# Attention chunks in a chained kernel: GpSimd makes the next unit's products first, then scales k, then writes the next unit's diagonal

### Which function is being tuned?

```python
for t in range(S):
    kt, vt, rt = (k[:, :, t], v[:, :, t], r[:, :, t])
    cur = np.einsum('bhd,bhe->bhde', u[None] * kt, vt)
    y[:, :, t] = np.einsum('bhd,bhde->bhe', rt, state + cur)
    state = w[None, :, :, None] * state + np.einsum('bhd,bhe->bhde', kt, vt)
```

### Which lines change?

GpSimd's loop turns each unit's three pieces of work around. Two pieces are for the next unit now, so the diagonal of unit 1 is written ahead of the loop. On SyncE a copy of the register that holds the older expert's end is made through a maximum with zero; the value is the same.

```diff
-            num, last_end, older_end = (sp.alloc_register(name) for name in ("num", "last_end", "older_end"))
+            num, last_end, older_end, free_at = (sp.alloc_register(name) for name in ("num", "last_end", "older_end", "free_at"))
...
                 n = sp.snap(num, min_val=1, max_val=2 * E)
-                free = sp.snap(older_end, min_val=0, max_val=NSLOT)
+                sp.reg_alu(free_at, older_end, 0, ALU.max)
+                free = sp.snap(free_at, min_val=0, max_val=NSLOT)
...
             scale_k(0)
+            diagonal(1)
             for n in range(1, NU):
-                diagonal(n)
+                if n + 1 < NU:
+                    products(n + 1)
                 if n < NU - 2:
                     scale_k(n)
                 if n + 1 < NU:
-                    products(n + 1)
+                    diagonal(n + 1)
```

### Where does the old version spend its time?

The page is one execution under the profiler, slowest core; times in us unless marked ns, Lnnn a source line. Parts: engine busy times, 40 slices in busy tenths (PEclk is TensorE's granted clock), DMA queues, the critical chain, the costliest instruction groups (busy, mean ns, idle before and its releaser), DMA issues.

```text
span 383.7 us, 10322 instructions
## 1 busy us (share of the span) xinstructions
PE 361.3 (94%) x3278; PEld 351.6 (92%) x3279; DVE 205.2 (53%) x537; ACT 136.9 (36%) x285; POOL 164.3 (43%) x291
## 2 busy tenths in 40 slices
PE   6799999979899999999999998989999999999990
PEld 6789998969899999999999998879999999999990
DVE  3757776696798555555555584755115555154110
ACT  4346667504344111222222242015214555255110
POOL 4887886043355333333333261345434424344311
PEclk9669999989999999999999999699999999999996
DMA  7957991369999111111111502079279996591100
GB/s 249 414 205 272 344 406 56 103 178 365 387 393 345 44 41 41 41 41 41 41 41 41 205 5 47 10 212 359 64 226 346 350 320 230 194 348 54 31 22 17
DMA packets 31472, 68.41 MB, mean 178 GB/s; under 512 B 5525, under 2 KB 21188, under 8 KB 31312
## 3 DMA queue, kind: packets, MB, share of 16 engines
q1 hardware_dynamic: 27696, 57.76, 42.4%
q0 software_dynamic: 3744, 10.23, 8.2%
HBM read 59.15 MB, written 10.14 MB: 181 GB/s over the span
## 4 chain that ended last, share of the span: by engine, by line
PE 85%; DMA 6%; DVE 2%; POOL 2%; issue 1%; ACT 1%; SPq 1%; ACTq 0%; POOLq 0%; DVEq 0%
PE p_h L1254 36%; PE p_o L1276 29%; DMA w_sb<-in_moe_w 3%; PE p_y L1149 3%; PE p_sc L1164 3%; PE p_y L1136 3%; PE p_xt L1231 2%; DMA nat<-in_rkv 2%; PE p_o L1086 2%; PE p_x L1125 2%; PE p_tab L1125 2%; PE p_kv L1115 1%; DMA xg<-x_rows,src_idx 1%; PE p_sl L1198 1%; POOL prod L551 1%
## 5 line engine op out<-in xcount | busy, mean ns | idle before, releaser
L1254 PE MATMUL p_h<-xT,w_sb 128*128 128x128 f32 x1296 | 149.3, 275 | 2.5 <-DMA w_sb<-in_moe_w 1.5
L1254 PEld LDWEIGHTS p_h<-xT,w_sb 128*128 128x128 f32 x1296 | 148.3, 192 | 3.2 <-DMA w_sb<-in_moe_w 1.9
L1018 DVE SCALAR_TENSOR_TENSOR h_lo<-p_h,h_hi 128x512 fp32r<-128x512 f32 x54 | 37.3, 691 | 79.8 <-ACT h_hi L782 78.7
L1035 DVE CUSTOM_DVE_ANT_0 lg_prod<-y_row,wg_all 128x384 f32<-128x384 f32 x112 | 55.7, 552 | 41.7 <-ACT y_row L792 41.6
L1276 PE MATMUL p_o<-w_hi,h_hi 128*128 x216 | 75.2, 348 | 0.0
L1276 PE MATMUL p_o<-w_lo,h_hi 128*128 x216 | 73.0, 338 | 0.0
L1276 PE MATMUL p_o<-w_hi,h_lo 128*128 x216 | 73.0, 338 | 0.0
L782 ACT ACTIVATE h_hi<-p_h 128x512 fp32r<-128x512 f32 x54 | 32.3, 598 | 113.0 <-PE p_h L1254 111.1
L590 POOL TENSOR_TENSOR dst_mark<-zeros 128x1 f32<-128x1 f32 x54 | 14.8, 273 | 107.7 <-DVE y_row L1035 68.5
L868 DVE TENSOR_TENSOR w_lo<-w_raw,w_hi 128x1024 fp32r<-128x1024 f32 x36 | 41.9, 1220 | 7.9 <-ACT w_hi L680 7.1
L1276 PEld LDWEIGHTS p_o<-w_hi,h_hi 128*128 128x128 f32 x216 | 40.6, 188 | 0.1
(11 more groups left out here) (183 smaller groups left out, 378.2 us busy)
## 6 DMA issues: line engine op xcount, KB each, us to landing
w_raw<-in_moe_w SPq DMA_DIRECT2D x12, 1536.0 KB
w_sb<-in_moe_w SPq DMA_DIRECT2D x12, 1536.0 KB
nat<-in_rkv SPq DMA_DIRECT2D x11, 576.0 KB, 9.0
krT<-in_kr_by_dim SPq DMA_DIRECT2D x12, 512.0 KB, 7.9
x_rows<-x_rows SPq DMA_DIRECT2D x12, 192.0 KB, 2.2
out<-zeros SPq DMA_DIRECT2D x1, 2304.0 KB
wg_all<-in_moe_w_gate_by_expert SPq DMA_DIRECT2D x1, 1536.0 KB
xg<-x_rows,src_now POOLq DMA_INDIRECT x27, 3.2
```

Source lines behind the costliest of these rows:

```text
L1018: stt(h_lo[:, at, :], p_h[n][:, :, :], 0.0, h_hi[:, at, :].bitcast(F32), ALU.max, ALU.subtract).then_inc(h_ready[layer], 1)
L1035: last = nv.tensor_tensor_reduce(out=lg_prod[:, n, :], in0=y_row[par][:, 0:DM], in1=wg2_all[:, e, :], op0=ALU.mult, op1=ALU.add, scale=1.0 ...
L1254: last = mm(p_h[half][:, f, :], w1_sb[place][:, c, col:col + P], xT[:, c, :], start=(c == 0), stop=(c == DC - 1))
```

### How long did it take before?

| What | Value |
|---|---|
| Time, median of 3 runs | 383.48 us (383.24 to 383.63) |
| Span of the profiled execution | 383.7 us |
| TensorE busy | 361.3 us, 94% |
| VectorE / ScalarE / GpSimd busy | 205.2 / 136.9 / 164.3 us |
| Attention on TensorE, first scores to last rows | 10.91 to 71.78 us |
| Granted TensorE clock, 11 to 12 us, 13 to 25 us, 26 to 29 us | 1.00, 0.50, 1.00 |
| Wait for the second expert's first weights, layer 0, in the chain of waits | DMA of 12.71 us, from 85.43 |

### What was expected?

TensorE was taken to set the steady pace, and a chain from GpSimd's products the start. Taking 0.96 us out of it, with full clock back some 3 us earlier, was to gain 2.0 us: 381.7 us, range 380.8 to 383.1.

### Did it help?

New time over old: 0.9951, so close to no change.

The kernel after takes 381.65 us in the median of 12 runs, against 383.01 us for the kernel before in 12 runs beside it. The ratio is 0.9951, with a 95% interval of 0.9935 to 0.9967: about 0.5% faster. It leaves out one execution after that fell in a slower state of the chip (385.88 us), and it is not the quotient of the two medians, which is 0.9964. The point forecast was 381.7 us, the range 380.8 to 383.1.

What follows compares the result with a forecast made beforehand.

Steps and rivals of the forecast that it cites:

- The chain at the start: Start, units 1 and 2: GpSimd's products gate VectorE, scaled r and unit 2's scores; one operation of 0.96 us leaves.
- The stop shrinks to about 0.2 us: TensorE's stop ahead of unit 2's scores, 1.15 us in the profile before, was to shrink to about 0.2 us.
- The clock as a second term: Behind that stop, full clock returns some 3 us earlier; unit 3's scores start near 25.3 us, a gain of 2.0 us.
- No gain in the steady part: Later units: TensorE sets the pace, GpSimd has 0.67 us to spare; earlier products and later scaled k gain nothing.
- The register operation, taken at under 0.1 us: The register operation on SyncE costs under 0.1 us where it is waited for at all.
- The slower way: Shifted work meets a TensorE stop behind the router; half clock some 3 us longer, near 384.5 us; chance of slower 0.06.

Runs made afterwards that it cites:

- the scaled r first in the old order: GpSimd's old order plus the register operation, VectorE scaling the next unit's r ahead of summing its bonus, against the kernel before: 384.44 us, ratio 1.0015.

### Why was the prediction right, and where its reasons were not?

The kernel became about 0.5% faster: 381.65 us against 383.01, where 381.7 was forecast. The main cause is that GpSimd makes unit 2's products one operation (0.96 us) earlier, which shortens TensorE's stop ahead of unit 2's scores. That is worth more than its length. In the five traces in which unit 2's products came at about the old time and the stop was left without matmuls or had 24 in it, TensorE ran at half clock between the scores of units 2 and 3, at least for a part of the way. In the five in which they came one operation earlier (three of the change, one with the new order in unit 1 alone, one with 24 matmuls added to the change) it did not.

**The chain at the start: right.** I held that the products of unit 2 gate VectorE's bonus, the scaled r and the scores, and that one operation leaves this chain. Counted from unit 1's first product, unit 2's scores start after 7.32 us in place of 8.28, in all three traces. With the new order in unit 1 alone the kernel took 381.62 us, as much as with the whole change; with one GpSimd operation of 0.79 us put back ahead of unit 2's products it took 383.08 us, against 383.35 before. The interval of that last run (0.9953 to 1.0005) decides nothing by itself; in its trace unit 2's scores are back at 8.20 us and the half clock is back.

**"The stop shrinks to about 0.2 us": wrong.** I took the stop of 1.15 us from one trace in which TensorE already ran at half clock and so filled the hole with slow work. Where the work ahead of it runs at full clock, the stop is 3.33 us in the old order and 2.3 to 2.5 us in the new one; in the one trace of the change with half clock ahead of it, it is 1.52 us. The saving of 0.96 us was the right term, the stop around it was not.

**The clock as a second term: right in kind, not in its course.** I expected full clock to come back about 3 us earlier. In the traces of the new order it did not fall behind this stop at all. With GpSimd's order left as it was and 40 matmuls on a tile of ones, whose result is not used, put into the stop, the clock held and the kernel took 381.78 us against 383.31, ratio 0.9947 (0.9929 to 0.9964): the clock alone gives about as much as the change does. In the traces it is worth 1.52 us up to unit 3's scores. With the old order half clock began near 12.4 us in one execution and between 20 and 22 us in another. The Trainium skill (TensorE: Matmul & The Clock Gate, Part 1) says that the number of slow matmuls in the warm-up differs between runs of one kernel. The traces of the change show such a difference later in the kernel: of three executions, one has half clock from 11.8 to 15.2 us and two have none between 9 and 30 us.

**"No gain in the steady part", with 0.67 us to spare on GpSimd: wrong.** I took the 0.67 us for which GpSimd is idle ahead of each diagonal for a reserve. It is none. It is the way from the products over VectorE's sum back to the diagonal, a part of a closed round of 4.72 us on GpSimd and VectorE, against 4.66 us for a unit on TensorE. Before, TensorE was late by its half clock and the two ran side by side, so nothing waited. Where the clock holds, the old order makes TensorE follow at 4.72 us. In the new order the sum runs beside the scaling of k, and the round is 4.02 us where nothing else holds it. In the traces this is worth 0.75 us (59.91 us from unit 1's first product to the router with the new order in unit 1 alone, 59.16 with it everywhere); the times do not resolve it. With the order changed in the later units alone, TensorE was late and nothing came of it (383.22 us, as before).

**The sum.** In the traces the way from unit 1's first product to unit 3's scores is 14.52 us with the register operation alone and 11.97 us with the change, 2.55 us less (in the execution shown before, which lost the clock earlier, it was 15.78): 1.52 by the clock, as the 40 matmuls showed, and the other 1.03 by the order. From there to the router both take 47.2 us. The forecast was 2.0 us, from 0.96 us and a clock term of about 1 us; against these traces the clock term was set too small. The measured ratio of 0.9951 is 1.9 us, and two repetitions gave 0.9965 and 0.9964, which is 1.3 to 1.4; by the medians it is 1.36, 1.54 and 0.94 us. All of that is less than the 2.55 us of the traces. I take it that in part of the timed executions the clock falls in the new order too. This is argued from the times, which lie closer together (379.9 to 380.9 us) with 24 matmuls in the stop, and from the mean granted clock (0.982 with these matmuls, 0.976 to 0.979 with the change alone), and no trace shows it. A cost of the register operation could make up a part as well.

**Luck in the number.** The 381.7 us are 2.0 us less than the 383.7 us of the one profiled span. The kernel before measured 383.01 us in the end, 0.7 us less, and the gain by the medians was 1.36 us, 0.64 us less than forecast. The two errors cancel, and that the time came within 0.1 us of the forecast is luck; the range did not need it.

**The register operation, taken at under 0.1 us: not settled.** Alone it gave 384.10 us against 383.22, ratio 1.0022 (0.9996 to 1.0048). It brings no gain. The interval doesn't exclude a cost of up to 1.8 us; its trace shows none (61.70 us from unit 1's first product to the router's first count, 308.6 us from there to the end of the span).

**The slower way: it did not come.** From the router's first count to the end of the span it took 308.3 to 309.5 us in all traces, in either order, so the gain was not given back there.

### What carries over to other kernels?

An idle time that repeats ahead of an instruction with another engine as its releaser is slack only if that engine was itself waiting for a third. If it was waiting for this engine's last result, the idle time is part of a closed round; add the round up and compare it with the pace of the engine that seems to bound. And a stop of TensorE should be priced twice, by its length and by the clock behind it, from more than one trace: at half clock TensorE fills its own holes with slow work and makes a stop look short. Where a stop can't be removed, a few matmuls on ones in it are worth a try; here 40 of them gave about what the reordering gave, while 24 in the same stop did not hold the clock. The change with 24 matmuls had a lower median than either alone (380.47 us), though the intervals are close to each other.

### What did the runs show of the hardware?

- Single executions of one kernel start differently. Unit 1's products began between 9.39 and 11.49 us after the start in the traces, with the landing of their input (9.32 us in the earliest, 11.42 us in the latest), and everything behind them hangs on it. Two single profiles 6.4 us apart stood for a change of 1.3 to 1.9 us.
- The clock did not fall by the length of one stop alone. It fell behind stops of 3.33, 2.85 and 2.56 us, and also behind one of 1.89 us (with 24 matmuls ahead of it) and one of 1.78 us (with the scaled r first in the old order), and held across stops of 2.29, 2.39 and 2.51 us. A fall ahead of the stop cost nothing where it was over before unit 2's scores (7.32 us from unit 1's first product with it and without it).
- GpSimd's operations of 128x384 float32 start 0.96 to 1.10 us apart and are shown about 1.00 us long, so that neighbours overlap in the timeline. The diagonal with 128x512 elements takes the same 1.00 us from start to start, though it has a third more elements. Of the same 128x384 elements, the table of u multiplied by itself took only 0.79 us from start to start. The Trainium skill (Perfetto Trace Analysis, Per-instruction lifecycle) advises to time GpSimd by the spacing of starts; the 0.96 us by which unit 2's products come earlier is such a spacing, and unit 2's scores moved by the same 0.96 us (7.32 in place of 8.28 us behind unit 1's first product).
